# Odd heads' block products on the other half of the partitions, and block products in two half banks

## The diff under test

All heads are still computed in both halves. For the odd heads (index `o` = 1 in the program's order of heads), several products now write to the other half of the partitions than they read: `next_pair`, `last_left`, `whole_x`, `errors` and `past_values` go from half `x` to `x ^ o` or back, and `told_values` reads from there. The loops go over `j`, `o`, `x`, so that four neighbouring matmuls use the four 64x64 tiles. `first_pair`, `whole_t` and `final` keep row and column half the same. The block products' bank `BACK` becomes the second halves of two banks, one for each `o`; the told values stand in the first halves of the same banks, and the past values in the banks of the answers. The key transposes get one more wait, on the rest of the step before. The values are loaded in one DMA a step, ordered by step on the host.

```diff
-        UP, PAIRS, BACK, YS, PAST, TOLD = 0, 2, 4, 5, 6, 7
+        UP, PAIRS, YS, BACK = 0, 2, 4, 6
...
-        back = heads_of(BACK)
+        back = psum[:, BACK:BACK + 2, HH * R:2 * HH * R]
+        def back_of(g):
+            at = HH * R + g % HH * R
+            return psum[:, BACK + g // HH, at:at + R]
+        def crossed(x, o):
+            return rows_of(x ^ o)
...
         def past_of(o):
-            return psum[:, PAST + o, 0:HH * D].rearrange("p (j e) -> p j e", j=HH)
+            return psum[:, YS + o, 0:HH * D].rearrange("p (j e) -> p j e", j=HH)
         def told_of(o):
-            return psum[:, TOLD, o * HH * D:(o + 1) * HH * D].rearrange("p (j e) -> p j e", j=HH)
+            return psum[:, BACK + o, 0:HH * D].rearrange("p (j e) -> p j e", j=HH)
...
             def load_v(u):
-                c, b, w = u // B, u % B, u % 2
-                since(sp, q["rest_ready"], u)
-                for x in range(2):
-                    sp.dma_start(vals[rows_of(x), (u + x) % 2], a["v"][c, b][rows_of(x)]).then_inc(v_in[w], 16)
+                since(sp, q["rest_ready"], d - 1)
+                sp.dma_start(vals[:, d % 2], a["v"][d]).then_inc(v_in[d % 2], 16)
...
             def key_transposes(u):
                 since(pe, q["scores_taken"], 2 * u)
+                since(pe, q["rest_ready"], u - 1)
...
             def last_left(u):
-                for g in range(H):
-                    for x in range(2):
-                        last = mm(back[rows_of(x), g, :], inv[rows_of(x), u % 2, 1, g, :],
-                                  corr[rows_of(x), u % 2, (LV - 1) % 2, g, :], start=True, stop=True)
+                for j in range(HH):
+                    for o in range(2):
+                        for x in range(2):
+                            g, rows = o * HH + j, crossed(x, o)
+                            last = mm(back_of(g)[rows_of(x)], inv[rows, u % 2, 1, g, :],
+                                      corr[rows, u % 2, (LV - 1) % 2, g, :], start=True, stop=True)
...
             def next_pair(u, level):
-                for g in range(H):
-                    for x in range(2):
-                        part = corr[rows_of(x), u % 2, (level - 1) % 2, g, :]
+                for j in range(HH):
+                    for o in range(2):
+                        for x in range(2):
+                            g = o * HH + j
+                            rows, to = (rows_of(x), crossed(x, o))[::1 if level % 2 == 0 else -1]
+                            part = corr[rows, u % 2, (level - 1) % 2, g, :]
                             if level < LV:
-                            last = mm(pairs_of(g)[rows_of(x)], part, inv[rows_of(x), u % 2, :, g, :],
+                                last = mm(pairs_of(g)[to], part, inv[rows, u % 2, :, g, :],
                                           start=True, stop=True)
...
             def whole_x(u):
+                            last = mm(back_of(g)[crossed(x, o)], corr[rows_of(x), u % 2, LV % 2, g, :],
+                                      inv[rows_of(x), u % 2, 0, g, :], start=True, stop=True)
...
             def errors(u):
-                for g in range(H):
+                for j in range(HH):
                     for part in range(2):
-                        for x in range(2):
+                        for o in range(2):
+                            for x in range(2):
+                                g = o * HH + j
+                                last = mm(back_of(g)[crossed(x, o)], nm[rows_of(x), u % 2, part, g, :],
...
             def final(u):
+                        rows = crossed(x, g // HH)
+                        last = mm(back_of(g)[rows], corr[rows, u % 2, 0, g, :],
+                                  inv[rows, u % 2, 0, g, :], start=True, stop=True)
...
             def past_values(d):
-                            last = mm(past_of(o)[rows_of(x), j, :], kq[lanes_of(o), u % RING, x, j, :],
+                            last = mm(past_of(o)[crossed(x, o), j, :], kq[lanes_of(o), u % RING, x, j, :],
                                       state[lanes_of(o), u % B, j, :], start=True, stop=True)
...
             def told_values(d):
-                            last = mm(told_of(o)[rows_of(x), j, :], xfin[rows_of(x), u % 2, o * HH + j, :],
-                                      rest[rows_of(x), o * HH + j, :], start=True, stop=True)
+                            last = mm(told_of(o)[rows_of(x), j, :], xfin[crossed(x, o), u % 2, o * HH + j, :],
+                                      rest[crossed(x, o), o * HH + j, :], start=True, stop=True)
```

More of the change, by code:

```diff
@@ L60 @@
 R_ID, R_NUP, R_PAIR, R_LAST, R_E = 0, 1, 2, 3, 4
-N_R = 5
+N_R = R_E + HH
 def constants():
@@ L71, in constants @@
     small_planes.append(1.0 * (((i // s) % 2 == 1) & (j // s == i // s - 1)) - (i == j))
-    small_planes.append(E_SCALE * (i == j))
+    small_planes += [E_SCALE * (i == j)] * HH
     masks = [1.0 * (((j // s) % 2 == 1) & (i // s == j // s - 1)) - (i == j) for s in LEVELS[:-1]]
@@ L175, in program @@
         keys = sbuf(at, "keys", [P, H, PAD])
-        vals = sbuf(at, "vals", [P, 2, H, D])
+        vals = sbuf(at, "vals", [P, 2, 2, HH, D])
         mb = sbuf(at, "mb", [P, 2, HH, R])
@@ L251, in program, with by_side, flat_sides, side_plane @@
         stored = [sem(f"stored{w}") for w in range(TURN)]
-        UP, PAIRS, BACK, YS, PAST, TOLD = 0, 2, 4, 5, 6, 7
+        UP, PAIRS, YS, BACK = 0, 2, 4, 6
+        RANKS = HH * D
         HB = H // 2
-        def heads_of(bank):
-            return psum[:, bank, :].rearrange("p (g t) -> p g t", g=H)
-        back = heads_of(BACK)
+        back = psum[:, BACK:BACK + 2, HH * R:2 * HH * R]
+        back_heads = back.rearrange("p o (j t) -> p o j t", j=HH)
+        def back_of(g):
+            at = HH * R + g % HH * R
+            return psum[:, BACK + g // HH, at:at + R]
+        def by_side(ap):
+            return ap.rearrange("p (o j) t -> p o j t", o=2)
+        def flat_sides(ap):
+            return ap.rearrange("p (o j) t -> p o (j t)", o=2)
+        def side_plane(k):
+            return planes64[:, k:k + 1, None, :].to_broadcast([P, 2, HH, R])
+        def crossed(x, o):
+            return rows_of(x ^ o)
         def question_slot(u):
@@ L334, in group_begun, with last_turn @@
             return [piece[0]] if piece and piece[1] == 0 else []
+        def last_turn():
+            return FIRST_GROUP + (C * PIECES + FIRST_SLOT - 1) // SPLITS
         def ranked_by(u):
@@ L339, in ranked_by @@
                        if piece_of(v, at) and piece_of(v, at)[0] and piece_of(v, at)[1] == RANK)
-        def last_turn():
-            return FIRST_GROUP + (C * PIECES + FIRST_SLOT - 1) // SPLITS
         def tiles_of_turns(eng, tile):
@@ L404, in load_q, with load_v @@
                 sp.dma_start(kq[:, question_slot(u)], a["qT"][c, b]).then_inc(q_in[w], 16)
-            def load_v(u):
-                c, b, w = u // B, u % B, u % 2
-                since(sp, q["rest_ready"], u)
-                for x in range(2):
-                    sp.dma_start(vals[rows_of(x), (u + x) % 2], a["v"][c, b][rows_of(x)]).then_inc(v_in[w], 16)
+            def load_v(d):
+                since(sp, q["rest_ready"], d - 1)
+                sp.dma_start(vals[:, d % 2], a["v"][d]).then_inc(v_in[d % 2], 16)
             def send(u):
@@ L440, in turn @@
                         load_w12(n)
-                if live(u) and u:
+                if 0 < u <= UNITS:
                     load_v(u)
@@ L693, in take_whole_t @@
                 act.wait_ge(q["whole_t_done"], u + 1)
-                nc.scalar.activation(inv[:, u % 2, 1], back, ACT.Copy).then_inc(q["whole_t_taken"], 1)
+                nc.scalar.activation(flat_sides(inv[:, u % 2, 1]), back, ACT.Copy).then_inc(q["whole_t_taken"], 1)
             def take_whole_x(u):
                 act.wait_ge(q["whole_x_done"], u + 1)
-                nc.scalar.activation(inv[:, u % 2, 0], back, ACT.Copy).then_inc(x_taken[LV + 1], 1)
+                nc.scalar.activation(flat_sides(inv[:, u % 2, 0]), back, ACT.Copy).then_inc(x_taken[LV + 1], 1)
             def take_told(d):
@@ L706, in take_told @@
                 nc.scalar.activation(told[rows].rearrange("p (o j) e -> p o (j e)", o=2),
-                                     psum[rows, TOLD, 0:2 * HH * D].rearrange("p (o e) -> p o e", o=2), ACT.Copy).then_inc(q["told_taken"], 1)
+                                     psum[rows, BACK:BACK + 2, 0:HH * D], ACT.Copy).then_inc(q["told_taken"], 1)
             def take_y(d):
@@ L928, in last_part @@
                 dve.wait_ge(q["left_done"], u + 1)
-                nc.vector.tensor_tensor(corr[:, u % 2, LV % 2], back, plane64(R_LAST, H), ALU.mult
+                nc.vector.tensor_tensor(by_side(corr[:, u % 2, LV % 2]), back_heads, side_plane(R_LAST), ALU.mult
                                         ).then_inc(part_ready[LV], 1)
@@ L934, in take_error @@
                 dve.wait_ge(q["error_done"], u + 1)
```

(80 more changed lines are left out.)

## The program it belongs to

```python
def _attn_ref(q, k, v, beta):            # B=4, H=8, S=768, D=48
    k_n = k / (norm(k, axis=-1) + 1e-06)
    state = zeros((B, H, D, D))
    for t in range(S):
        y[:, :, t] = einsum('bhd,bhde->bhe', q[:, :, t], state)
        v_old = einsum('bhde,bhd->bhe', state, k_n[:, :, t])
        state = state + beta_t * einsum('bhd,bhe->bhde', k_n[:, :, t], v[:, :, t] - v_old)
    return y

x = attention output, laid out as (3072, 384)
x = ((x @ w1) * (x @ w2)) @ w3 @ w_out   # d_ff 1024
logits = x @ w_gate + modality_bias      # 8 experts, each token goes to the largest
out[mask_e] = gate * (relu(x @ w1_e) @ w2_e)
```

## Where the time went without the edit

| | |
|---|---|
| time, median of three | 942.2 us |
| span of the profiled execution, first to last instruction | 940.9 us |
| mean granted TensorE clock | 0.978 |
| TensorE busy over the span | 876.1 us (93%), 12005 matmuls |
| TensorE weight loads busy | 732.6 us (78%) |
| VectorE, ScalarE, GpSimd busy | 491.4, 342.7, 325.0 us |
| TensorE busy from 0 to 140 us | 118.1 us |
| TensorE busy from 280 to 420 us | 138.6 us |
| TensorE waits between 200 and 600 us | 3.0 us, 2.8 of them the pair products' (line 1342) for VectorE's transposed part (line 923) |
| share of the last-ending chain | TensorE 80%, VectorE 7%, GpSimd 5% |

### Its profile

One profiled execution on the slowest core, in us unless ns is written; L12 is line 12 of the kernel. 1 busy time (PEld: TensorE's weight loads), 2 busy tenths in 40 slices (PEclk: granted clock), 3 DMA queues, 4 the chain that ended last, 5 costly groups with the idle time before them and its releaser, 6 DMA issues.

```text
span 940.9 us, 29630 instructions
## 1 busy us (share of the span) xinstructions
PE 876.1 (93%) x12005; PEld 732.6 (78%) x12006; DVE 491.4 (52%) x880; ACT 342.7 (36%) x628; POOL 325.0 (35%) x373
## 2 busy tenths in 40 slices
PE   4999989999999999999999999994499999999995
PEld 3766657788778877887788779893389899998985
DVE  2567757665776576666765651424563333333331
ACT  1344444444544454445444531320452222222121
POOL 5334444444444444444443300850112222212221
PEclk9999999999999999999999999997699999999998
DMA  7434321111121112111211010103801111111111
GB/s 245 122 108 128 85 53 37 39 44 43 38 73 39 39 39 73 39 40 39 73 30 31 19 44 15 45 1 133 321 27 45 49 36 40 40 42 42 42 43 29
DMA packets 44874, 58.06 MB, mean 62 GB/s; under 512 B 8792, under 2 KB 37224, under 8 KB 43856
## 3 DMA queue, kind: packets, MB, share of 16 engines
q1 hardware_dynamic: 41232, 45.86, 16.2%
q0 software_dynamic: 3520, 10.44, 3.6%
HBM read 42.11 MB, written 9.84 MB: 55 GB/s over the span
## 4 chain that ended last, share of the span: by engine, by line
PE 80%; DVE 7%; POOL 5%; issue 3%; ACT 2%; DMA 2%; SPq 0%; DVEq 0%; POOLq 0%; ACTq 0%
PE banks L1481 19%; PE banks L1627 12%; PE banks L1641 12%; PE banks L1499 11%; PE banks L1342 4%; PE banks L1409 3%; PE banks L1451 3%; PE banks L1658 2%; PE banks L1419 2%; PE banks L1302 2%; PE banks L1431 2%; DVE xr L983 1%; POOL nm L563 1%; DVE corr L923 1%; POOL inv L567 1%
## 5 line engine op out<-in xcount | busy, mean ns | idle before, releaser
L1481 PE MATMUL banks<-xr,w12r 128*128 128x512 f32 x864 | 221.7, 404 | 0.7 <-DVE xr L983 0.7
L1481 PEld LDWEIGHTS banks<-xr,w12r 128*128 128x128 f32 x864 | 156.5, 189 | 36.2 <-DVE xr L983 1.1
L1627 PE MATMUL banks<-experts,kept 128*128 x486 | 123.4, 408 | 8.9 <-DVE experts L1234 8.1
L1627 PEld LDWEIGHTS banks<-experts,kept 128*128 128x128 f32 x486 | 91.9, 194 | 29.9 <-issue 9.6
L1641 PE MATMUL banks<-experts,kept 128*128 x624 | 115.0, 340 | 0.0
L1499 PE MATMUL banks<-kept,hr 128*128 128x392 f32 x576 | 112.1, 346 | 0.0
L551 POOL TENSOR_TENSOR kb<-keys,beta_sb 128x384 f32<-128x384 f32 x24 | 29.0, 1209 | 234.5 <-PE banks L1441 234.5
L1641 PEld LDWEIGHTS banks<-experts,kept 128*128 128x128 f32 x624 | 107.3, 188 | 0.0
L1499 PEld LDWEIGHTS banks<-kept,hr 128*128 128x128 f32 x576 | 100.7, 188 | 2.0
L916 DVE TENSOR_TENSOR picked<-inv,masks_sb 128x512 f16<-128x512 f16 x96 | 48.8, 508 | 69.9 <-ACT inv L682 68.6
L682 ACT ACTIVATE inv<-banks 128x512 f16<-128x512 f32 x96 | 57.2, 596 | 70.2 <-PE banks L1342 69.0
(11 more groups left out here) (159 smaller groups left out, 1358.1 us busy)
## 6 DMA issues: line engine op xcount, KB each, us to landing
raw<-in_moe_w SPq DMA_DIRECT2D x6, 1536.0 KB, 7.3
kq<-in_qT SPq DMA_DIRECT2D x24, 256.0 KB, 2.7
kept_rows<-rows SPq DMA_DIRECT2D x6, 770.0 KB, 4.5
kraw<-in_k SPq DMA_DIRECT2D x24, 192.0 KB, 2.5
vals<-in_v SPq DMA_DIRECT2D x48, 96.0 KB, 2.5
w3T<-in_w3T SPq DMA_DIRECT2D x8, 512.0 KB, 4.5
w<-in_w SPq DMA_DIRECT2D x8, 384.0 KB, 3.7
xT<-yT SPq DMA_DIRECT2D x48, 64.0 KB, 2.1
```

The costliest lines, as they stand in the source:

```text
L1481: last = mm(psum[:, UP + w, :], w12r[:, p, w, k, j * P:(j + 1) * P], xr[:, r, k, :], start=(k == 0 and p == r), stop=(k == KT - 1 and p == 1))
L1627: last = mm(psum[:, f, :], xsr[:, w, p, k, :], experts[:, bass.ds(slot * (2 * WE) + at, FF // 2)], start=(k == 0 and p == r), stop=(k == K ...
```

## A guess before measuring

The prediction took TensorE to bound the attention stage: 1.5 us saved a turn, 36 us over 24 turns, less 7 us of waits, nets 29 us, so 913 us, range 902 to 926.

## On the chip

The edit saved 2.8% of the run time.

The changed kernel takes 916.1 us (914.2 to 917.2) against 942.3 us, a ratio of 0.9715 with a 95% interval of 0.9703 to 0.9726: 26 us faster.

What follows compares the result with a forecast made beforehand.

Steps and rivals of the forecast that it cites:

- TensorE sets the time in the attention stage: Attention stage, until about 560 us: TensorE almost always busy, 3 us waited from 200 to 600 us; time saved there shortens the run.
- Four tiles cost about half of two: Small block products: 32 instructions of 64 columns take 1.13 us on two tiles (questions), 0.49 us on four (answers).
- the told values: Told values, 32 instructions of 48 columns taking 0.97 us on two tiles: forecast to fall by 0.5 us a turn.
- The pair products of levels 2 to 4: 0.8 us a turn: Pair products of levels 2 to 4: from about 0.5 to 0.26 us each, 0.8 us a turn in all.
- The 64-column products: 0.25 us a turn: Last left factor, level 5, whole X and two-part error: 0.25 us together, being near an issue pace of about 15 ns.
- The sum: 1.5 us a turn: Savings of pair products, told values and 64-column products per turn: 1.5 us, over 24 turns 36 us.
- Waits take back 7 us: Level 2 pair products waiting for VectorE's transposed part, more lost in the first six turns: 7 us taken off the saving.
- The way to a slower end: Copy, mask and transpose chain uncovered at every level, key transposes' wait delaying turns 0.3 us: 948 us; chance of slower 0.02.

## Afterwards

### Why the prediction was right

The kernel was forecast at 913 us with a range of 902 to 926 and took 916.1 us. The main cause is that the odd heads' products moved to the two tiles of TensorE's array that stood empty: with that crossing alone undone, and every other part of the change kept, the kernel took 945.5 us, 0.26% over the kernel before.

**TensorE sets the time in the attention stage.** This held, but for the six early turns below. A turn is counted from the first level's products of one unit to those of the next. In the 17 later turns a turn went from 23.2 to 21.9 us, while the busy time of each other engine changed by about 2 us over the whole span.

**Four tiles cost about half of two.** The forecast took this from groups of the same kernel: 32 instructions of 64 columns on two tiles took 1.13 us (the questions), on four 0.49 us (the answers). It held: the told values went from 0.97 to 0.50 us, and back to 0.97 us with the crossing undone. The pair of rows was a weaker witness than it looked, as the 1.13 us are no pure pace: the answers wait in the program for the end of the questions and start 0.07 us after it (409.00 and 1.06 us busy, then 410.13). The Trainium skill's page "TensorEngine Tiling (Array Packing)", in "Key Properties", states that different tiles can load weights and multiply in parallel. This trace agrees: 16 products of 64 columns take 0.13 us spread over four tiles and 0.25 us on two.

**The pair products of levels 2 to 4: 0.8 us a turn.** This was a little too much. Level 2 went from 0.54 to 0.35 us, level 4 from 0.44 to 0.22 us, and level 3 with the final product before it from 0.82 to 0.59 us, 0.64 us in all. Levels 2 and 3 stand before dense products of 128 rows and columns, level 4 before other small ones, and a level 2 group pays 0.10 us more than a level 4 group before and 0.13 us more after, a part that does not halve.

**The 64-column products: 0.25 us a turn, because instructions were thought to leave at 15 ns each.** This term was mis-sized by its reason. The last left factor ran its 16 products in 0.13 us, 8 ns each, half of the 0.25 us before. The 15 ns were what the answers' 64 columns in 32-bit floats take on four tiles, not a pace of issue. Last left factor 0.12, level 5 0.10, whole X 0.12 and errors 0.08 us make 0.42 us. The errors would have given more. In the last two turns, where level 2 does not wait, their 32 products take 0.27 us to the start of level 2, again 8 ns each, against 0.53 us before. In the other turns level 2 starts right at the end of their 0.45 us of busy time or later, while in the kernel before it starts 0.16 us ahead of their busy end where nothing holds it. In the turn read here the part that level 2 needs was transposed at 383.32 us, and level 2 started at 383.38:

```profile
382.61 0.71 DVE L938 STREAM_TRANSPOSE corr<-picked 128x512 f16<-128x512 f16 x1
```

So it waits there in the turns with dense products of 392 columns too, and a list of idle times does not show it. Over the 17 later turns the time from the errors to level 2 did not fall at all (13.1 us in all before, 13.5 us after). The forecast had said that what the errors save would be lost to VectorE's part, and there all of it was.

**The sum: 1.5 us a turn.** With the told values' 0.47 us the visible terms are 0.64 + 0.47 + 0.42 = 1.53 us. The two sizes that were off cancelled, and that the sum came out right is luck to that extent.

**Waits take back 7 us.** The place was right (level 2, most in the first six turns), the size too small: 23 turns at 1.53 us are 35.2 us and gave 24.6 us, so 10.6 us came back. The six early turns gave 2.1 us in place of 9.2, and the 17 later ones 22.5 in place of 26.0, with level 2's listed wait up from 3.0 to 5.8 us there. What held them was shown by moving one VectorE instruction behind the level 1 mask, the sums of squares that wait for GpSimd: the kernel after fell from 916.1 to 902.6 us, the kernel before, measured again beside it, only from 943.6 to 936.9 us. With that order the change is worth 34 us and the six turns give 9.6 us. The forecast had the wait, but not this cause of it.

**What the 7 us left out: TensorE's clock.** In the six early turns of the kernel after it was granted 0.96 on average, and 1.00 in those of the kernel before. Two stretches, right behind level 2's waits of 2.32 and 1.91 us, had 0.60 (100.4 to 103.5 us) and 0.54 (121.2 to 124.5 us). The second of them, and the same place with the VectorE instruction moved:

```profile
121.22 0.45 PE L1371 MATMUL banks<-inv,corr 64*64 64x128 f16 x16 [1.91 <-DVE corr L938]
121.59 2.98 PE L1485 MATMUL banks<-wo_x,w3T 128*128 128x392 f32 x4
124.50 0.52 PE L1419 MATMUL banks<-inv,corr 64*64 64x64 f16 x12
```

```profile
111.87 0.42 PE L1371 MATMUL banks<-inv,corr 64*64 64x128 f16 x16
112.22 1.58 PE L1485 MATMUL banks<-wo_x,w3T 128*128 128x392 f32 x4
113.73 0.44 PE L1419 MATMUL banks<-inv,corr 64*64 64x64 f16 x16
```

The four dense products took 2.91 us from start to start and not 1.51, so most of them ran at 1.2 GHz and not at 2.4; behind the other wait it was 2.71 us. Together that is 2.6 us lost. With the VectorE instruction moved no wait of level 2 there was longer than 1.0 us, both places ran at full clock, and the six turns became 10.9 us shorter, of which 4.8 us are listed waits of the pair products. That the long waits bring the low clock is the likely reading and was not tested by itself: a wait of 1.98 us in an earlier turn was followed by full clock. A further stretch at 0.5 to 0.65, where the dense work passes to the feed-forward products, stands in all three kernels (0.64 from 134 to 138 us in the kernel after, 0.61 from 141.6 to 145 us in the kernel before).

**The way to a slower end**, the chain of copy, mask and transpose uncovered at every level and the new wait of the key transposes at 0.3 us in every turn, did not come. The new wait was seen once, for 0.6 us (once for 1.4 us with the crossing undone). Among the pair products the chain was uncovered at level 2 alone; only with the VectorE instruction moved did level 3 wait too, twice for 0.4 us. All parts of the change but the crossing (half banks, loop order, the single load of v, the new waits) cost about 2.5 us together; they were not parted.

### What to carry to other kernels

Where small matmuls use two 64x64 tiles on the diagonal, count the array's four tiles and look for groups in the same kernel that already use all of them: their rate is the rate to forecast, once it is checked that the next group does not wait for the end of the one that is timed. Before summing the savings, follow the consumer's own program order behind each group: an unrelated instruction that waits on a third engine can stand ahead of the one that matters, and a faster TensorE only uncovers it. When a group's start equals the busy end of the one before, where it used to come earlier, look at the engine that feeds it: in this kernel the wait was already there, though no idle time is listed.

### What the runs showed of the hardware

The tiles run ahead of each other. In the changed kernel two products of level 3 start while four of the final product's are still to come:

```profile
386.06 0.38 PE L1419 MATMUL banks<-inv,corr 64*64 64x64 f16 x12
386.25 0.24 PE L1371 MATMUL banks<-inv,corr 64*64 64x128 f16 x2
386.27 0.23 PE L1419 MATMUL banks<-inv,corr 64*64 64x64 f16 x4
386.33 0.40 PE L1371 MATMUL banks<-inv,corr 64*64 64x128 f16 x14
```

The final products (line 1419) are ahead in the program and lie on the diagonal tiles; half of level 3's lie on the other two, which are free. With the loops turned so that eight products on one pair of tiles come before eight on the other, the kernel took 920.7 us, only 4.6 us more than with the tiles alternating, and level 2's 16 products 0.37 us. The Trainium skill's page "TensorE: Matmul & The Clock Gate", in "The mechanism", says that matmuls start and end strictly in the order of the program. By the recorded starts of this trace that does not hold between different tiles (386.25 us against 386.27), and the measurement decides; ends are modelled in it and show nothing on that.

From start to start, a product of 64x64 by 64 columns in 16-bit floats costs 8 ns on four tiles and 16 ns on two (0.13 and 0.25 us for 16, the last left factor); one of 128 columns 14 ns and 28 ns (0.22 and 0.44 us for 16, level 4).
